# The low halves of A: from two VectorE operations to one GpSimd operation a unit

### What is the reference?

```python
# delta rule, per batch (4) and head (8), 768 steps, head dim 48
k_n = k / (norm(k) + 1e-6)
for t in range(S):
    y[:, :, t] = q_t @ state
    state = state + beta_t * outer(k_t, v_t - state @ k_t)
# dense MLP, 384 -> 2048 -> 384
h = x @ w_in;  x = (h * sigmoid(h)) @ w_out
# 8 experts, 384 -> 1024 -> 384, weighted by a balanced gate
P = exp(x @ w_gate - max);  8 times: P /= rows, P /= columns, P *= N / E
out = sum_e P[:, e] * (relu(x @ w1[e]) @ w2[e])
```

### What does the change do?

The low half of A is made by one GpSimd operation of 128 x 1024 in step 4 of the period in which the unit is x, where VectorE made two of 128 x 512 in steps 1 and 2 of the next. The semaphore of al counts one a unit. For the first unit it stands ahead of the loop.

```diff
@@ TensorE, apply_ia(d)
-                pe.wait_ge(s_al, 2 * d.n + 2)
+                pe.wait_ge(s_al, d.n + 1)
@@ GpSimd
+            def low_a(x):
+                pool.wait_ge(s_ah, x.n + 1)
+                nc.gpsimd.tensor_tensor(al[x.p3][:, :, :], a32[:, :, :], ah[x.p3][:, :, :],
+                                        ALU.subtract).then_inc(s_al, 1)
...
             low_kb(first)
+            low_a(first)
...
                     if d and s == 6:
                         low_s(d)
+                    if x and s == 4:
+                        low_a(x)
@@ VectorE, mask_a(x, odd)
-                    dve.wait_ge(s_al, 2 * x.n)
+                    dve.wait_ge(s_al, x.n)
@@ VectorE
-            def low_a(x, part):
-                dve.wait_ge(s_ah, x.n + 1)
-                nc.vector.tensor_tensor(al[x.p3][:, part, :], a32[:, part, :], ah[x.p3][:, part, :],
-                                        ALU.subtract).then_inc(s_al, 1)
...
-                    if e and s == 2:
-                        low_a(e, GROUPS[0])
...
-                    if e and s == 1:
-                        low_a(e, GROUPS[1])
```

### Where does the old version spend its time?

How to read it: one execution, slowest core, us unless ns; L and a number is a source line. 1 busy time by engine, 2 the same in 40 slices (tenths; PEclk the granted TensorE clock), 3 DMA queues, 4 the chain that set the end, 5 groups by cost and what they waited for, 6 DMA issues and landing times.

```text
span 2228.1 us, 58674 instructions
## 1 busy us (share of the span) xinstructions
PE 2129.0 (96%) x25270; PEld 1608.5 (72%) x25270; DVE 1592.3 (71%) x3313; ACT 1005.0 (45%) x1889; POOL 697.8 (31%) x636
## 2 busy tenths in 40 slices
PE   3689999999999999999999999999999999999999
PEld 3577788787778866677777766667777766667776
DVE  6877777777776457777777777777777777777666
ACT  3565665555556544333333444343334444343333
POOL 5233333323332342243332332232232232223112
PEclk9789999999999999999999999999999999999999
DMA  3211110101100100000000000000000000000000
GB/s 95 84 20 24 24 24 17 20 20 24 24 17 10 58 29 29 1 30 30 1 2 29 29 1 29 29 2 30 29 1 30 29 1 29 30 1 1 30 29 30
DMA packets 92834, 54.21 MB, mean 24 GB/s; under 512 B 75776, under 2 KB 89088, under 8 KB 92192
## 3 DMA queue, kind: packets, MB, share of 16 engines
q1 hardware_dynamic: 89712, 44.14, 7.2%
q10 hardware_dynamic: 2864, 6.30, 0.8%
HBM read 45.72 MB, written 4.72 MB: 23 GB/s over the span
## 4 chain that ended last, share of the span: by engine, by line
PE 86%; DVE 8%; POOL 3%; issue 2%; ACT 2%; DMA 0%; SPq 0%; DVEq 0%; POOLq 0%
PE pC L808 17%; PE pM L798 16%; PE pA L808 8%; PE pP L798 8%; PE pZ L798 8%; PE pM L708 7%; PE pM L722 7%; PE pX L808 4%; PE pP L530 2%; PE pC L502 2%; POOL norm L930 1%; PE pX L553 1%; PE pZ L557 1%; DVE p L1331 1%; DVE IP L1377 1%
## 5 line engine op out<-in xcount | busy, mean ns | idle before, releaser
L1017 POOL TENSOR_TENSOR mid<-s,mid 128x1024 f16<-128x1024 f32 x144 | 306.5, 2129 | 975.7 <-ACT mid L1240 975.6
L808 PE MATMUL pC<-wop,mid 128*128 128x192 f16 x4608 | 396.5, 246 | 0.0
L798 PE MATMUL pM<-x,wop 128*128 128x512 f16 x1728 | 388.6, 379 | 0.0
L808 PEld LDWEIGHTS pC<-wop,mid 128*128 128x128 f16 x4608 | 381.8, 98 | 0.0
L798 PEld LDWEIGHTS pM<-x,wop 128*128 128x128 f16 x1728 | 169.0, 98 | 203.9
L1229 ACT ACTIVATE h<-pP 128x512 f32<-128x512 f32 x96 | 57.3, 597 | 513.4 <-PE pP L798 513.4
L1240 ACT ACTIVATE mid<-s 128x1024 f16<-128x1024 f32 x192 | 203.0, 1057 | 141.3 <-DVE s L1627 139.5
L951 POOL TENSOR_TENSOR mid<-g,mid 128x256 f16<-128x256 f32 x192 | 141.5, 740 | 263.5 <-ACT mid L1127 261.9
L708 PE MATMUL pM<-x,mid 128*128 128x256 f16 x1728 | 209.7, 274 | 13.9 <-DVE g L1436 11.6
L722 PE MATMUL pM<-mid 128*128 128x256 f16 x1728 | 208.3, 278 | 0.0
L808 PE MATMUL pA<-wop,mid 128*128 128x192 f16 x2304 | 205.8, 246 | 2.0 <-DVE mid L1605 2.0
(11 more groups left out here) (227 smaller groups left out, 3613.2 us busy)
## 6 DMA issues: line engine op xcount, KB each, us to landing
stage<-in_moe_w SPq DMA_DIRECT2D x15, 1536.0 KB, 6.7
k_in<-in_k SPq DMA_DIRECT2D x24, 192.0 KB, 3.5
x<-in_q SPq DMA_DIRECT2D x24, 192.0 KB, 2.7
v_in<-in_v SPq DMA_DIRECT2D x24, 192.0 KB, 2.7
out<-mid SPq DMA_DIRECT2D x12, 384.0 KB, 2.4
x<-in_moe_w_in ACTq DMA_DIRECT2D x1, 3072.0 KB, 10.8
x<-in_moe_w_out ACTq DMA_DIRECT2D x1, 3072.0 KB, 12.7
wop<-in_moe_w SPq DMA_DIRECT2D x1, 1536.0 KB, 10.3
```

What stands on the lines that cost most here:

```text
L798: ins = pe.matmul(dst[:, :], a, b, start=kd == 0 and m_ == 0, stop=kd == KD - 1 and m_ == 2)
L808: ins = pe.matmul(bank_[:, i * DH:(i + 1) * DH], a, b, start=start and i == 0 and j == js[0] and m_ == 0, stop=stop and i == 1 and j == js ...
L1017: nc.gpsimd.tensor_tensor(aop[:, 1, S1:, j, :], s32[:, g % 2, :, :], aop[:, 0, S1:, j, :], ALU.subtract).then_inc(s_s_lo, 1)
```

### What were the times without the change?

| | |
|---|---|
| time, median of 3 | 2228.22 us (2227.84 to 2228.54) |
| profiled execution, time / span | 2229.85 us / 2228.1 us |
| granted clock, mean | 0.984 |
| PE busy | 2129.0 us, 96% |
| DVE busy | 1592.3 us, 71% |
| ACT busy | 1005.0 us, 45% |
| POOL busy | 697.8 us, 31% |
| one low half of al on DVE, 128x512, median | 682 ns, 48 of them |

### What was expected?

TensorE was taken to bound the kernel beside the MLP, VectorE's queue before it. The terms -3.2 + 3.1 came to nothing, with a little for removed waits: 2227.5 us, range 2223.0 to 2231.5.

### Did it help?

About level: a run takes 0.30% more time than it did.

The changed kernel took 2235.10 us (median of 8 runs, 2233.78 to 2236.59) against 2228.53 us (8 runs, 2227.77 to 2229.72) for the kernel before. The ratio is 1.0030, 95% interval 1.0020 to 1.0041: 6.6 us slower, outside the range that was predicted. The two traces differ by 5.5 us of span (2228.1 to 2233.6).

What follows compares the result with a forecast made beforehand.

Steps and rivals of the forecast that it cites:

- the collision: Four early units: GpSimd's operation starts as VectorE builds the diagonal blocks; 0.78 us lost in each, about 3.1 us.
- a weight split might stretch too: Behind the diagonal blocks in the four early units: a weight split may take longer too; no size given.
- The gain: Before the MLP, 24 to 120 us: low halves stand on the chain, 0.60 us each, about 3.2 us to be gained.
- neither gain nor loss: About 20 of 24 units, beside the MLP: VectorE's relief of 1.36 us a unit is lost in idle time.
- way to a slower end: Stretch of the diagonal blocks on the path in all 24 units: 15.5 us more, 2243.7 us; any slower end 0.15.

### Why was the prediction wrong?

**The main cause.** The kernel became 6.6 us slower because VectorE's diagonal blocks, which start within 0.5 us of GpSimd's new operation, stand still until that operation of 2.1 to 2.4 us ends. In four units before the MLP begins, where VectorE's queue is the path, a pair of blocks went from 0.85, 0.85, 0.79 and 0.85 us to 2.69, 2.69, 2.33 and 2.49 us: 6.9 us. With the one change that GpSimd starts after the blocks instead of beside them, the time was that of the kernel before (ratio 0.9997, 0.9988 to 1.0006), and with VectorE making the low halves of the first five units and GpSimd all others, it was so too (0.9999, 0.9990 to 1.0008).

**The step that failed: the size of the hold-up.** The prediction named the collision, and put it at 0.78 us a unit, 3.1 us in all. It took that from a row beside the MLP, where the blocks take 1.63 us instead of 0.85. But what GpSimd ran beside them there were low halves of g (an intermediate tile of the MLP), of 0.74 us each. The stretch in that row was not a fixed price of a collision; it went with the length of what GpSimd ran. The operation that the change adds is three times as long, and its 2.1 us stood in the same prediction. The hold-up measured 1.84, 1.84, 1.54 and 1.64 us, 6.9 us in all where the prediction had 3.1.

**Named, but not counted.** The prediction said that a weight split might stretch too. Two did: not behind the new operation but behind GpSimd's low halves of the keys (1.93 us instead of 1.33) and of the state (1.82 instead of 1.23), which now met them. The squares of the keys stretched as well (1.41 instead of 0.95 us), because GpSimd's product of the keys with beta had moved beside them. Together 1.65 us.

**The gain was a little too high.** The prediction took 3.2 us for the low halves' share of the chain before the MLP. With no engine making them, the first g of the MLP came 0.98 us earlier in spite of a start that was 1.22 us later: 2.2 us. Part of what VectorE saves ends in waits for ScalarE: in the changed kernel VectorE idles 0.94 us for the high half of u in the last unit ahead of the MLP, where it had no such wait before.

**The sum with measured sizes.** 6.9 + 1.65 - 2.2 = 6.3 us, and the MLP's first g came 6.15 us later. Beside the MLP 0.8 us came back in the trace, so the span grew by 5.5 us. The medians differ by 6.6 us (4.5 to 9.1 by the interval). The 1.1 us between the two is that the profiled execution of the kernel before was itself 1.3 us above its median (2229.85 us), and that of the changed kernel 0.2 us (2235.28 us).

**What held.** Beside the MLP the prediction expected neither gain nor loss. TensorE's waits there are nearly the same (13.7 us for the keys, 7.8 us for g against 7.6), and the stretch from the first g to the first expert matmul took 688.2 us against 689.0. The blocks are held there just as long in odd periods (2.69 us), but VectorE has idle time around them: the operation behind them started at once instead of 1.05 us later, and the next wait for TensorE was 1.22 us instead of 2.04. In even periods they already stood behind two low halves of g, and stayed at 1.64 us. The prediction's way to a slower end, the stretch on the path in all 24 units (2243.7 us), therefore did not come; the loss is larger holds in four units. The same idle time kept VectorE's relief worthless: with no low halves made at all, that stretch took 689.3 us.

**Who waits for whom.** The traces show one engine that stands until the other is through, within 0.14 us. The blocks, with two inputs in SBUF, ended 0.28 us after GpSimd's operation, of the 0.42 us that one takes alone. The split of a weight, which has two inputs in SBUF too, took 3.19 us when GpSimd was 0.02 us ahead of it, and 1.23 us when it was 0.05 us ahead itself. VectorE's operations with one input in PSUM kept their 0.69 us. The Trainium skill, page "SBUF — State Buffer", section "Who interferes with whom", says that a VectorE instruction with two inputs in SBUF and a GpSimd instruction that reads SBUF exclude each other, and that the one that starts later waits until the other is through. This case's traces agree, by the numbers just given.

### What carries over to other kernels?

When work moves to GpSimd, look at what VectorE starts at the moment that releases it: a neighbour with both inputs in SBUF was charged nearly the whole remaining length of the GpSimd operation, here 1.5 to 1.8 us of 2.1 to 2.4 a unit, more than the 1.36 us that VectorE was spared. Price such a collision by the length of the new operation, never by the stretch seen beside a shorter one. One wait that lets the short VectorE operation go first took the whole loss away here, and it is in the stage where VectorE's queue is the path that this has to be looked at, not in the average.

### What did the runs show of the hardware?

- A held operation shows no idle time: the wait is inside its duration (0.42 us became 2.26 us), so VectorE's busy time fell by only 3.0 us after 32.6 us of work had left it.
- It works both ways: GpSimd's operation took 3.15 us instead of 2.12 when VectorE's weight split had started 0.05 us before it.
- Between two GpSimd operations that follow each other at once, the waiting VectorE operation got through: with two halves of 128 x 512 the pair of blocks took 1.72 us where it started first, and 2.23 and 2.39 us where each block stood behind one half.
- Two inputs in SBUF are not the only case. In the kernel in which GpSimd waits for the blocks, VectorE's copy of v, which reads one SBUF tile, took 0.77 us beside GpSimd's low half of the keys instead of the 0.35 us that it takes in the kernel before, and ended 0.22 us after it (86.29 against 86.07 us):

```profile
85.16 0.91 POOL L918 TENSOR_TENSOR kbl<-kb,kbh 128x384 f16<-128x384 f32 x1
85.52 0.77 DVE L1395 COPY r<-v_in 128x384 f32<-128x384 f32 x1
```
